# Order of the attention work beside the second MLP: alpha scan behind the last gate, reciprocals behind the scores, row statistics later

### Which function is being tuned?

```python
for t in range(S):
    state = alpha[:, :, t, :, None] * state + np.einsum('bhd,bhe->bhde', k[:, :, t], v[:, :, t])
    y[:, :, t] = np.einsum('bhd,bhde->bhe', q[:, :, t], state)
...
h = np.maximum(x @ w_in, 0.0)
for k in range(K):
    conv_out += conv_w[k][None, None, :] * hp[:, k:k + S, :]
gate = 1.0 / (1.0 + np.exp(-conv_out))
x = h * gate @ w_out
...
xn = (x - mu) / np.sqrt(var + 1e-06) * g_ln
out = x + np.maximum(xn @ w_ch1, 0.0) @ w_ch2
```

### What does the change do?

Of the list of each window only the places change. The second chunk's alpha work ("a", Bc) moves from behind "z 0" to behind the item "proj 5", which stands right behind the last gate product (in the first window alone, where TensorE turns that chunk's alpha, to behind chunk A's turned keys). The reciprocals of each next chunk move from behind the previous chunk's outputs to right behind its scores and turned keys, all four together. The outputs of chunk A move behind the three "turn" items, its "x" is ahead of "z 2", and the "qk" of B and C come one MLP item earlier. The row statistics move from behind "z 8" to behind "z 10", which is behind the third chunk's masks.

```diff
-            if f == LAG + 5:
+            if f == LAG + 7:
                 mlp += [("stat", j) for j in range(TPW)]
         mlp += [("res", j) for j in range(TPW)]
 
-        beside = {("cx", CT - 1): [("sc", A), ("kt", A)],
-                  ("z", 0): [("a", Bc)],
-                  ("z", 1): [("out", A), ("upd", A)],
-                  ("z", 2): [("x", A), ("inv", (Bc, 0)), ("inv", (Bc, 1))],
-                  ("proj2", 0): [("inv", (Bc, 2)), ("inv", (Bc, 3))],
-                  ("z", 3): [("qk", Bc)],
+        def inverses(n):
+            return [("inv", (n, i)) for i in range(NI)]
+
+        beside = {("cx", CT - 1): [("sc", A), ("kt", A)] + inverses(Bc),
+                  ("turn", CT - 1): [("out", A), ("upd", A), ("x", A)],
+                  ("z", 2): [("qk", Bc)],
                   ("proj2", 1): [("a", Cc)],
-                  ("proj2", 2): [("sc", Bc), ("kt", Bc)],
-                  ("z", 5): [("inv", (Cc, 0))],
-                  ("proj2", 3): [("out", Bc), ("upd", Bc)],
-                  ("z", 6): [("x", Bc), ("inv", (Cc, 1)), ("inv", (Cc, 2))],
-                  ("proj2", 4): [("inv", (Cc, 3))],
-                  ("z", 7): [("qk", Cc)],
+                  ("proj2", 2): [("sc", Bc), ("kt", Bc)] + inverses(Cc),
+                  ("proj2", 3): [("out", Bc), ("upd", Bc), ("x", Bc)],
+                  ("z", 6): [("qk", Cc)],
                   ("proj2", 5): [("a", An)],
-                  ("proj2", 6): [("sc", Cc), ("kt", Cc)],
-                  ("z", 9): [("inv", (An, 0))],
-                  ("proj2", 7): [("out", Cc), ("upd", Cc)],
-                  ("z", 10): [("x", Cc), ("inv", (An, 1)), ("inv", (An, 2))],
-                  ("proj2", 8): [("inv", (An, 3))],
+                  ("proj2", 6): [("sc", Cc), ("kt", Cc)] + inverses(An),
+                  ("proj2", 7): [("out", Cc), ("upd", Cc), ("x", Cc)],
                   ("z", 11): [("qk", An)]}
+        if Bc < EARLY:
+            beside["cx", CT - 1].insert(2, ("a", Bc))
+        else:
+            beside["proj", FT1 - LAG] = [("a", Bc)]
```

### Where does the old version spend its time?

The page is one execution under the profiler, slowest core; times in us unless marked ns, Lnnn a source line. Parts: engine busy times, 40 slices in busy tenths (PEclk is TensorE's granted clock), DMA queues, the critical chain, the costliest instruction groups (busy, mean ns, idle before and its releaser), DMA issues.

```text
span 691.7 us, 12888 instructions
## 1 busy us (share of the span) xinstructions
PE 642.3 (93%) x5141; PEld 610.0 (88%) x5141; DVE 520.8 (75%) x952; ACT 233.3 (34%) x470; POOL 83.2 (12%) x109
## 2 busy tenths in 40 slices
PE   6999899899998999899998999989999999999997
PEld 5888799899898998799987998979988898899897
DVE  6888876787986977779777879668798697438613
ACT  2566342254221531134312442215422253115310
POOL 2574311200001000100001000010000000000000
PEclk9999999999999999999999999999999999999999
DMA  8943035220352014330243203512044300100020
GB/s 188 260 115 91 23 75 139 65 81 1 73 145 84 10 36 104 82 91 1 51 99 82 80 1 69 126 45 72 7 93 120 84 9 17 31 1 34 2 34 34
DMA packets 123237, 47.65 MB, mean 69 GB/s; under 512 B 86799, under 2 KB 122410, under 8 KB 123178
## 3 DMA queue, kind: packets, MB, share of 16 engines
q1 hardware_dynamic: 113696, 34.23, 22.4%
q10 hardware_dynamic: 9482, 12.60, 5.5%
HBM read 37.37 MB, written 4.72 MB: 61 GB/s over the span
## 4 chain that ended last, share of the span: by engine, by line
PE 48%; DVE 37%; issue 6%; ACT 5%; POOL 2%; DMA 1%; ACTq 0%; DVEq 0%; SPq 0%
DVE k_main L685 6%; PE bank L946 4%; DVE cv L724 4%; PE bank L926 4%; PE bank L952 4%; PE bank L947 4%; PE bank L927 3%; PE bank L931 3%; DVE g_lo L764 3%; DVE decay L705 3%; PE bank L830 3%; DVE q_hat L697 3%; PE bank L856 3%; PE bank L967 2%; PE bank L966 2%
## 5 line engine op out<-in xcount | busy, mean ns | idle before, releaser
L596 ACT ACTIVATE g_hi<-bank 128x384 fp32r<-128x384 f32 x96 | 47.1, 491 | 233.8 <-PE bank L952 233.8
L764 DVE SCALAR_TENSOR_TENSOR g_lo<-bank,g_hi 128x384 fp32r<-128x384 f32 x96 | 51.7, 539 | 80.7 <-ACT g_hi L596 80.7
L946 PE MATMUL bank<-x_hi,w_ch_hi 128*128 128x384 f32 x288 | 102.2, 355 | 0.6 <-ACT x_hi L585 0.6
L947 PE MATMUL bank<-x_hi,w_ch_lo 128*128 128x384 f32 x288 | 98.0, 340 | 0.0
L967 PE MATMUL bank<-w_ch_lo,g_hi 128*128 128x384 f32 x288 | 97.1, 337 | 0.0
L724 DVE SCALAR_TENSOR_TENSOR cv<-h,small_t,cv 128x384 f32<-128x384 f32 x128 | 81.4, 640 | 20.7 <-ACT cv L573 13.4
L966 PE MATMUL bank<-w_ch_hi,g_hi 128*128 128x384 f32 x288 | 96.6, 335 | 0.0
L926 PE MATMUL bank<-g_hi,w_out_hi 128*128 128x384 f32 x192 | 67.3, 351 | 11.2 <-DVE g_hi L740 11.2
L685 DVE RECIPROCAL k_main<-decay 128x128 f32<-128x128 f32 x88 | 75.8, 912 | 0.0
L491 POOL TENSOR_SCALAR_AFFINE_SELECT sc<-sc 128x512 f32<-128x512 f32 x48 | 29.9, 648 | 377.6 <-ACT sc L547 377.6
L952 PE MATMUL bank<-x_lo,w_ch_hi 128*128 128x384 f32 x288 | 66.5, 339 | 0.0
(11 more groups left out here) (115 smaller groups left out, 1125.1 us busy)
## 6 DMA issues: line engine op xcount, KB each, us to landing
a_in<-in_alpha_dram SPq DMA_DIRECT2D x72, 96.0 KB, 2.4
q_in<-in_q_dram SPq DMA_DIRECT2D x72, 96.0 KB, 2.4
k_in<-in_k_dram SPq DMA_DIRECT2D x72, 96.0 KB, 2.4
v_in<-in_v_dram SPq DMA_DIRECT2D x24, 192.0 KB, 3.0
scratch<-scratch SPq DMA_DIRECT2D x128, 36.0 KB, 2.0
out_dram<-scratch ACTq DMA_DIRECT2D x24, 192.0 KB, 2.6
scratch<-in_moe_w_ch_dram ACTq DMA_DIRECT2D x9, 384.0 KB, 3.6
k_in<-in_k_dram SPq DMA_DIRECT2D x6, 192.0 KB, 4.7
```

What stands on the lines that cost most here:

```text
L764: nc.vector.scalar_tensor_tensor(out=g_lo[:, n % LAG, :], in0=ps_h[n % 2][:, 0:W], scalar=0.0, in1=g_hi[:, n % LAG, :].bitcast(F32), op0=A ...
L946: pe.matmul(dst, hi[:, wcols], x2_hi[:, c, :], start=c == 0, stop=False)
L947: pe.matmul(dst, lo[:, wcols], x2_hi[:, c, :], start=False, stop=False)
```

### How long did it take before?

| | |
|---|---|
| time, median of 3 | 693.74 us (693.48 to 696.66) |
| the profiled execution | 693.48 us |
| its span in the profile | 691.7 us |
| TensorE matmul busy | 642.3 us (93%) |
| VectorE busy | 520.8 us (75%) |
| ScalarE busy | 233.3 us (34%) |
| GpSimd busy | 83.2 us (12%) |
| granted TensorE clock, mean | 0.989 |

### What was predicted before the run?

The prediction took TensorE, busy 93% of the span, as the bound, so only its waits could be won: 693.7 - 26.2 (masks and scaled keys) + 2 (new short waits) = 669.5 us, range 666 to 676.

### Faster or slower?

Run time went down by 4.4%.

The kernel with the change takes 663.32 us (median, 663.15 to 663.70) against 693.61 us (693.30 to 696.66) before: a ratio of 0.9555, 95% interval 0.9528 to 0.9582. That is 30.3 us less. No instruction was added or removed (12,888 in both). One execution of all those reported here, at 700.4 us of the kernel with only the reciprocals moved, was in a slow state; it is left out of the ratios but not out of that kernel's median.

A forecast was written before the change was run, and what follows sets the result against it.

The forecast's parts named there:

- two kinds of TensorE's waits, 26.2 us: TensorE: outputs waiting for GpSimd's masks, 13.7 us in 6 waits, and scores for VectorE's scaled keys, 12.5 us in 12, go.
- the wait for g_hi: At the windows' starts: TensorE's 11.2 us wait mostly stays.
- the masks: Third chunk, GpSimd's order: masks stand behind the row statistics' powers; with the statistics behind them, that wait (13.7 us) goes.
- the second chunk's keys: VectorE's scaled keys of the second chunk: ready near 344.4 us instead of 348.1, against a need at 346.5.
- 2 us for new waits: At z 2 (0.4 us of slack) and x_lo: 2 us allowed in all for new short waits.
- the sum: Whole kernel: 693.7 - 26.2 + 2 = 669.5 us, with no work added or removed.
- the slow case: VectorE's four reciprocals ahead of z and g_lo: TensorE waits over 4 us at three places in seven windows, near 705 us.
- the keys' wait: Scores' 12.5 us wait: VectorE idles early, then alpha work, reciprocals and scaling come in a row; alpha work fills idle time.

### Why was the prediction right in direction and too timid?

The prediction was 669.5 us, range 666 to 676; the kernel takes 663.3 us, below the range.

**The main cause of the gain** is the place of the attention's work in VectorE's order, above all the reciprocals, the scaling and the outputs' and x items' places taken together. TensorE stood for VectorE's scaled keys (12.5 us) and for GpSimd's masks (13.7 us, queued behind statistics that VectorE delivered), and both waits are gone: the waits of TensorE went from 45.6 to 22.1 us. VectorE itself idled 170.9 us of the span before (691.7 - 520.8) and 144.4 us after (661.4 - 517.0); since its work is nearly the same, that mostly repeats that the span shrank, and the runs are what shows the cause. With only the reciprocals behind the scores, the scaling one item earlier and the outputs' and x items' places, the kernel took a ratio of 0.9719, 19.5 us of the 30.9 us that the full change's ratio gives by 693.6 us. From that ratio of 0.9719, moving the second chunk's alpha work and reciprocals too gives 0.9553 (11.5 us more), moving the statistics instead 0.9659 (4.2 us more), and both 0.9555 (11.4 us more).

**Right: two kinds of TensorE's waits, 26.2 us, go.** Both fell to zero, and the wait for g_hi stayed, as forecast (11.2 and 11.5 us), though the kernel with the change has 1.5 us of waits for keys in the lead-in, which other runs show in varying size.

**Right in effect, too narrow in cause: the masks.** The prediction expected their wait to go because the statistics stand behind them. With the statistics put back ahead of the masks, and the rest of the change kept, the wait was 0.9 us in place of 13.7 us, and the time 664.8 us, not told apart from 663.3 us by the ratios (0.9553 and 0.9555). In the new order VectorE hands over the statistics early enough against the scores, and where they stand hardly matters.

**Right: the second chunk's keys, forecast about 2 us ahead of the need.** They were ready at 332.3 us and the scores started at 335.1 us, 2.8 us later; neither z 2 nor the scores waited.

**Sized right, placed wrong: 2 us for new waits.** The prediction allowed it for z 2, whose slack it put at 0.4 us, and for x_lo; nothing waited at either. New waits came elsewhere, 1.6 us for the copy of the turned keys in the first window, where TensorE turns the second chunk's alpha too soon behind it, and 1.5 us in the lead-in. With small changes in other waits the net is 23.5 us less, against 24.2 us forecast, so this term came out at 2.7 us.

**Failed: the sum, which had only the waits.** Its term for matmul busy time was zero, and 6.9 us came from there (642.3 to 635.4 us). About 5.1 us of it are three falls to half clock that no longer come, an estimate by the granted clock of stretches of 3 us. The trace of the kernel before showed this: the clock was 0.50 between 291 and 294 us, right behind a 2.71 us wait for the masks. With masks made late again in the new order by about 4.5 us more of GpSimd's work in each of six windows, the kernel took 688.3 us, 17.0 us of new waits and 8.5 us of longer matmuls, and the clock went from 0.997 to 0.985. There half clock accounts for the whole of the 8.5 us. So a wait of this kind cost, on average over the six, about one and a half times its length (25.0 / 17.0). By the same measure 26.2 us of waits would have been 38.5 us, more than the 30.3 us measured: the price differs from wait to wait. The remaining 1.8 us of the 6.9 us are open, and the clock is not all that moves the busy time: with the second chunk's alpha work and reciprocals put back it was 639.0 us, 3.6 us more than with the whole change, at the same mean clock of 0.997. The Trainium skill, "TensorE: Matmul & The Clock Gate", section "HAM oscillation — how this bites in real kernels", describes a kernel whose matmuls start at the lower clock behind each wait for a DMA. The trace here agrees in part, with waits for other engines: 0.50 behind the 2.71 us wait at 290 us, but behind the 2.71 us wait at 128.6 us the clock stayed at 1.00.

**Mis-added: the slow case.** The prediction put its strongest way to a slower time, over 4 us of waiting at three places in seven windows, near 705 us. That is 84 us on top of 667.5 us (693.7 - 26.2), 751.5 us. Nothing of the kind came: with the four reciprocals in one block, no matmul of the second MLP waited for VectorE.

**Not seen: that a part alone only moves a wait.** The prediction gave the masks' wait to the statistics' place and the keys' wait to the alpha work and reciprocals. The runs say that neither was won by such a move alone. The statistics moved alone gave 1.0 us (0.9985, interval to 1.0006): the six waits for masks, 13.7 us, turned into six waits for ScalarE's h, 13.9 us, since VectorE now ended each window late. The alpha work alone gave 3.2 us, the reciprocals alone 2.3 us. The three added are 6.5 us; the full change gives 30.9 us, but it also holds the earlier scaling and the outputs' and x items' places, which were not moved alone, so the difference is not all a joint effect. In reverse, undoing the statistics cost 0.1 to 1.5 us, by ratios and by medians, and undoing the second chunk's alpha work and reciprocals 7.2 to 8.4 us. With the reciprocals alone VectorE stood 2.12 us ahead of the scaling it could have done.

What stays open: the scaling one item earlier was not run without the reciprocals, nor the outputs' and x items' new places by themselves, so the 19.5 us are those of reciprocals, scaling and places jointly. Why some waits of 2.7 us bring a fall of the clock and others not was not tried, and 1.8 us of the shorter busy time have no cause shown.

### What carries over to other kernels?

Where the busiest engine waits at several places for one engine that runs a fixed order, look at where that engine stands idle in its order, not only at the waits one by one: move work forward into idle time, and whatever reads it forward too, because one move alone can turn a wait into another of the same size (here 13.7 us for masks into 13.9 us for h). Measure a part of such a change both ways, added alone and taken out alone; here they gave 1.0 us for the statistics added and 0.1 to 1.5 us taken out, not clear of zero by the ratios, and neither tells of the 30 us. And read the granted clock right behind each long wait of TensorE: what it shows there is part of the price of the wait.

### What did the runs show of the hardware that was not expected?

The kernel with the change spreads less than the one before: 663.15 to 663.70 us in four executions, at a granted clock of 0.995 to 0.997, against 693.3 to 696.7 us in four of the kernel before, which went up to 699.5 us in others. The clock is part of this but not all. Of the kernel with only the reciprocals moved, one execution took 688.5 us at a clock of 0.994 and another 697.3 us at 0.982; but two executions of the kernel before on one chip, both at 0.989, took 693.6 and 698.1 us. What makes that difference is not shown.

A wait of one length in one place is followed by a fall of the clock in one kernel and not in another. The 2.65 us for g_hi near 79 us brought a fall in the kernel before and none with the change, where the one fall of the windows came near 91 us, behind the 1.95 us for k_row that the change itself brought. With the masks made late it was the other way round, with the same two waits there: the fall came near 79 us and none near 91 us.
